# Chunk 0's q and k in two padded transfers on one DMA queue

## What was changed

Each half of the heads of chunk 0's q and k becomes one transfer of all 128 partitions with a piece of 4 KB each (512 KB with the padding rows, where two transfers of 160 KB were), both issued by SP's queue right behind the gates of chunk 0 and ahead of the later gates' rows. ScalarE's queue issues only the o gate and v in the opening. The layout of q and k in DRAM and in SBUF, now ordered by half and then by k and q, follows; the scores of chunk 0 take 64 rows with the padding instead of 40.

```diff
-        qk = sb(att, "qk_buf", [P, 2, 2, H, L])
+        qk = sb(att, "qk_buf", [P, 2, 2, 2, HU, L])
...
-        def load_qk0(engine, b, j):
-
-            heads = slice(HU * j, HU * (j + 1))
-            engine.dma_start(qk[half(b), 0, :, heads], qk_d[0, half(b), :, heads]).then_inc(qk0_in[j], 16)
...
             sp.dma_start(gates0[:], gates0_d).then_inc(gates0_in, 16)
+            for j in range(2):
+                sp.dma_start(qk[:, 0, j], qk_d[0, :, j]).then_inc(qk0_in[j], 16)
             sp.dma_start(gates_row[0:BH], gates_row_d).then_inc(gates_in, 16)
-            for j in range(2):
-                load_qk0(sp, 0, j)
-
-            sp.wait_ge(qk0_in[0], 16 * B)
+
+            sp.wait_ge(qk0_in[0], 16)
             load_w1(0)
...
-                nc.gpsimd.tensor_tensor(qdec[0:TWO], qk[0:TWO, c % 2, 1], qdec[0:TWO], ALU.mult).then_inc(qdec_ready, 1)
+                halves = qdec[0:TWO].rearrange("p (j x) t -> p j x t", x=HU)
+                nc.gpsimd.tensor_tensor(halves, qk[0:TWO, c % 2, :, 1], halves, ALU.mult).then_inc(qdec_ready, 1)
...
             act.dma_start(ogate[:], o_d[:, 0]).then_inc(o_in, 16)
-            for j in range(2):
-                load_qk0(act, 1, j)
             load_v(act, 0)
...
                 if c == 0:
-                    pe.wait_ge(qk0_in[j], 16 * B)
+                    pe.wait_ge(qk0_in[j], 16)
...
-                        rows = half(b, HALF if c else D)
-                        ins = nc.tensor.matmul(banks[:, s_bank(c, j, b), x * L:(x + 1) * L], qk[rows, c % 2, 0, h],
-                                               qk[rows, c % 2, 1, h], start=True, stop=True)
+                        rows = half(b, HALF)
+                        ins = nc.tensor.matmul(banks[:, s_bank(c, j, b), x * L:(x + 1) * L], qk[rows, c % 2, j, 0, x],
+                                               qk[rows, c % 2, j, 1, x], start=True, stop=True)
...
-    qk = np.pad(qk, ((0, 0), (0, 0), (0, HALF - D), (0, 0), (0, 0), (0, 0))).reshape(NCH, P, 2, H, L)
+    qk = np.pad(qk, ((0, 0), (0, 0), (0, HALF - D), (0, 0), (0, 0), (0, 0))).reshape(NCH, P, 2, 2, HU, L)
+    qk = qk.transpose(0, 1, 3, 2, 4, 5)
```

More of the change, by code:

```diff
@@ L930, in scores @@
                     for b in range(B):
-                        h = HU * j + x
-                        rows = half(b, HALF if c else D)
-                        ins = nc.tensor.matmul(banks[:, s_bank(c, j, b), x * L:(x + 1) * L], qk[rows, c % 2, 0, h],
-                                               qk[rows, c % 2, 1, h], start=True, stop=True)
+                        rows = half(b, HALF)
+                        ins = nc.tensor.matmul(banks[:, s_bank(c, j, b), x * L:(x + 1) * L], qk[rows, c % 2, j, 0, x],
+                                               qk[rows, c % 2, j, 1, x], start=True, stop=True)
                 ins.then_inc(s_ready, 1)
```

## The computation

```python
for t in range(S):                                   # attention
    m_new = np.maximum(f_gate[:, :, t] + m, i_gate[:, :, t])
    f_stab = np.exp(f_gate[:, :, t] + m - m_new)
    i_stab = np.exp(i_gate[:, :, t] - m_new)
    C = f_stab[..., None, None] * C + i_stab[..., None, None] * np.einsum('bhd,bhe->bhde', vt, kt)
    n = f_stab[..., None] * n + i_stab[..., None] * kt
    h_tilde = np.einsum('bhde,bhe->bhd', C, qt)
    denom = np.maximum(np.abs(np.einsum('bhd,bhd->bh', n, qt)[..., None]), 1.0)
    y[:, :, t] = sigmoid(o_gate[:, :, t]) * h_tilde / denom
x = y.transpose(0, 2, 1, 3).reshape(1536, 320)
x = ((x @ w_a) * (x @ w_b)) @ w_out                  # 320 -> 1536 -> 320
h = x @ w_in                                         # 320 -> 2048
out = np.maximum(0.01 * h, h) @ w_out2               # 2048 -> 320
```

## The kernel as it stood

| | before |
|---|---|
| time, median of 3 (lowest to highest) | 434.99 us (434.83 to 435.39) |
| the profiled execution's own time | 435.54 us |
| its span | 433.8 us |
| TensorE matmuls busy | 426.6 us (98%) |
| VectorE / ScalarE / GpSimd busy | 197.7 / 172.6 / 105.9 us |
| DMA over the span | 34.97 MB, mean 81 GB/s |
| granted TensorE clock | full in all slices |

### Profiler output for the unedited kernel

One profiled execution on the slowest core, in us unless ns is written; L12 is line 12 of the kernel. 1 busy time (PEld: TensorE's weight loads), 2 busy tenths in 40 slices (PEclk: granted clock), 3 DMA queues, 4 the chain that ended last, 5 costly groups with the idle time before them and its releaser, 6 DMA issues.

```text
span 433.8 us, 7404 instructions
## 1 busy us (share of the span) xinstructions
PE 426.6 (98%) x2943; PEld 376.9 (87%) x2943; DVE 197.7 (46%) x353; ACT 172.6 (40%) x353; POOL 105.9 (24%) x87
## 2 busy tenths in 40 slices
PE   7899999999999999999999999999999999999997
PEld 6699999999888878888888888999999999999996
DVE  5643757666274446425222226333343333433333
ACT  5677574643552632224222225333333333333332
POOL 1897933140140120069444420000000000000000
PEclk9999999999999999999999999999999999999999
DMA  6989226262070210060111110000010000010001
GB/s 182 379 330 370 109 89 239 72 258 71 0 256 3 70 63 2 1 233 2 66 68 66 66 35 0 2 0 2 0 63 0 2 0 2 20 42 0 2 1 60
DMA packets 11396, 34.97 MB, mean 81 GB/s; under 512 B 1354, under 2 KB 3338, under 8 KB 10082
## 3 DMA queue, kind: packets, MB, share of 16 engines
q1 hardware_dynamic: 10750, 33.34, 21.4%
q10 hardware_dynamic: 612, 1.16, 0.9%
HBM read 32.41 MB, written 2.05 MB: 79 GB/s over the span
## 4 chain that ended last, share of the span: by engine, by line
PE 92%; DMA 4%; ACT 1%; DVE 1%; issue 1%; SPq 0%; ACTq 0%; DVEq 0%
PE banks L1069 49%; PE banks L1107 19%; PE banks L1093 15%; PE banks L934 3%; PE banks L971 2%; DMA w_raw<-w 2%; DMA qk_buf<-qk 2%; PE banks L960 1%; PE banks L980 1%; DMA a_scratch<-a_cum 1%; PE banks L990 1%; PE banks L946 1%; ACT weights L551 0%; ACT y_transposed L569 0%; ACT hidden_high L643 0%
## 5 line engine op out<-in xcount | busy, mean ns | idle before, releaser
L1069 PE MATMUL banks<-x_parts,w_slots 128*128 128x512 f32 (+1 forms) x984 | 196.0, 350 | 0.4 <-ACT a_copy L636 0.3
L1069 PEld LDWEIGHTS banks<-x_parts,w_slots 128*128 128x128 f32 x984 | 158.7, 189 | 23.1 <-issue 0.8
L636 ACT ACTIVATE a_copy<-banks 128x512 f32<-128x512 f32 (+1 forms) x96 | 52.2, 543 | 132.4 <-PE banks L1069 132.2
L643 ACT ACTIVATE hidden_high<-banks 128x512 fp32r<-128x512 f32 (+1 forms) x96 | 52.3, 545 | 101.3 <-DVE banks L848 64.4
L857 DVE TENSOR_TENSOR hidden_low<-banks,hidden_high 128x512 fp32r<-128x512 f32 (+1 forms) x96 | 60.0, 625 | 62.3 <-ACT hidden_high L643 60.0
L848 DVE TENSOR_TENSOR banks<-banks,a_copy 128x256 f32<-128x256 f32 (+1 forms) x48 | 27.0, 563 | 85.4 <-PE banks L1069 78.0
L850 DVE SCALAR_TENSOR_TENSOR banks<-banks,a_copy 128x512 f32<-128x512 f32 x48 | 33.6, 699 | 69.8 <-ACT a_copy L636 69.8
L1093 PE MATMUL banks<-hidden_high,w_slots 128*128 128x256 f32 (+1 forms) x240 | 64.7, 343 | 0.0
L1107 PE MATMUL banks<-w_slots,hidden_high 128*128 128x320 f32 x216 | 47.8, 308 | 0.0
L1093 PE MATMUL banks<-hidden_low,w_slots 128*128 128x256 f32 (+1 forms) x144 | 47.4, 336 | 0.0
L1093 PEld LDWEIGHTS banks<-hidden_high,w_slots 128*128 128x128 f32 x240 | 41.3, 190 | 5.3 <-issue 0.6
(11 more groups left out here) (109 smaller groups left out, 336.0 us busy)
## 6 DMA issues: line engine op xcount, KB each, us to landing
w_raw<-w SPq DMA_DIRECT2D x12, 576.0 KB, 6.4
qk_buf<-qk SPq DMA_DIRECT2D x5, 1024.0 KB, 9.2
weights<-a_scratch SPq DMA_DIRECT2D x5, 1024.0 KB, 7.8
w_raw<-w SPq DMA_DIRECT2D x9, 352.0 KB, 2.7
w_raw_extra<-w SPq DMA_DIRECT2D x7, 352.0 KB, 5.6
tok_buf<-tok SPq DMA_DIRECT2D x6, 320.0 KB, 4.7
tok_buf<-tok SPq DMA_DIRECT2D x5, 336.0 KB, 3.1
o_gate<-og SPq DMA_DIRECT2D x5, 320.0 KB, 2.8
```

The source lines that it names most:

```text
L636: act.activation(acp[:, 0:t.size], banks[:, t.bank if t.layer else 0, 0:t.size], ACT.Identity).then_inc(copy_done, 1)
L643: act.activation(hh[:, t.n % 3, 0:t.size], banks[:, t.bank, 0:t.size], ACT.Identity).then_inc(high_done, 1)
L1069: ins = nc.tensor.matmul(banks[:, bank, 0:t.size], w, xs[:, xi, t.cols], start=(n == 0), stop=(n == len(terms) - 1))
```

## Forecast, written ahead of the run

TensorE was taken to hardly wait from 17.66 us on, so only the opening chain counted. VectorE's second multiply at 10.05 instead of 10.66 us left 0.6 us: 434.99 - 0.6 = 434.4 us, range 433.7 to 435.5 in 8 of 10 cases.

## Timing with the edit

The edit hardly moved the run time (+0.47%).

| | before | after |
|---|---|---|
| time, median of 9 runs each, on one chip (lowest to highest) | 435.14 us (434.42 to 435.83) | 437.26 us (436.17 to 438.08) |
| ratio after / before, 95% interval | | 1.0047 (1.0034 to 1.0061) |
| the profiled execution's own time | 435.54 us | 437.65 us |
| its span | 433.8 us | 435.9 us |

The kernel became slower, by 2.1 us in the medians and in the two profiled spans (435.9 - 433.8).

What follows compares the result with a forecast made beforehand.

Steps and rivals of the forecast that it cites:

- The scores can start at 7.25 us and end at 9.5: Opening, TensorE: chunk 0's score matmuls start at 7.25 us and end at about 9.5 instead of 10.57; at most 1.06 us won.
- The gates' rows land near 7.8 us: Opening, SP's queue: the later gates' rows, moved behind both halves of q and k, land near 7.8 us; VectorE's scan starts then.
- The rate behind the forecast: Opening transfers: an estimated 350 KB a us, after about 550 KB had moved by 4 us.
- The amount: Opening transfers: 1,888 KB instead of 1,504 KB, with 384 KB of padding added.
- The second multiply starts where the scan and the first multiply end: Opening, VectorE: scan ends at 9.35 us, first multiply at 10.05; the second starts there instead of 10.66, leaving 0.6 us.
- The weights are asked for earlier and do not limit: First projection's weights: asked for once the first half of q and k is there, so they come earlier and do not limit.
- the first premise: Projections, from 17.66 us on: TensorE hardly waits, so the change moves the end only by what it moves the opening chain.
- The way named to the other side: Opening at 240 KB a us: gates' rows land near 9.5 us, second multiply starts near 11.7, kernel takes 436.0 us.
- The gain that was hoped for: Opening: larger pieces on all 128 partitions bring VectorE's second multiply from 10.66 to 10.05 us, 0.6 us off the kernel.

## Review

### Why the prediction was wrong

**Main cause.** The change put the later gates' rows, 80 KB, behind all of chunk 0's q and k in one queue. They landed at 9.55 us, and VectorE runs its scan of them (1.54 us) before the opening multiplies. With only the rows moved back ahead of q and k the kernel took 435.09 us against 434.88 before (ratio 1.0005); as changed it took 437.26 against 435.14.

**The forecast was 434.4 us, the range 433.7 to 435.5; measured were 437.26 us.** The DMA view of the kernel after, 0 to 40 us in slices of 1 us:

```profile
GB/s 0 13 205 257 336 287 400 398 214 369 341 415 400 352 150 89 301 290 207 373 364 419 421 411 393 200 294 306 51 216 393 377 380 383 263 230 366 394 410 424
```

Step by step:

- "The scores can start at 7.25 us and end at 9.5": half right. They started at 7.60 us, as the first half had landed by 6.5 us and the gates' matmuls ended near 7.6, but the second half of q and k landed at 9.05 us, not near 7, so they ended at 10.3 us.
- "The gates' rows land near 7.8 us": this is the term that turned the sign. The rows could be used at 9.55 us. The rate behind the forecast, 350 GB/s, was good: from 4 to 8 us the profile shows 336, 287, 400 and 398. The amount was good too: about the 1,888 KB expected had been moved by 8 us (the slices up to there add up to 1,896). But what had been moved was not all of what stood first: in the records of single pieces the rows' own start from 7.4 to 8.4 us, while the first pieces of the weights start at 7.8, and the last of the rows' pieces ends at 8.7, some 0.8 us before the scan starts. Total bytes over the rate gives when the engines could be done with an amount, not when the last transfer of a queue is usable; here they lay 1.5 us apart.
- "The second multiply starts where the scan and the first multiply end": right as a mechanism. With 9.55 us it gives about 11.8 us; the trace has 11.6, 0.9 us later than before instead of 0.6 earlier.
- "The weights are asked for earlier and do not limit": wrong, and with it the first premise, that TensorE hardly waits once the projections run; here lies the second half of the loss in the profiled execution. The weights were asked for at 6.50 us instead of 8.28, but GpSimd got the first ones at 12.79 us instead of 12.45. SP's queue then waited 1.1 us for the scan before it could issue the next, and the DMA engines moved 120 GB/s at 14 to 16 us where they had moved 342. The next weights were issued at 14.30 us, against 14.14 before, so the head start of the first was gone. The gates' trip to DRAM and the weights behind it took 1.2 us longer, and TensorE waited 1.5 us near 41 us instead of 0.3. Why that trip took longer is not shown by the amount left to move: by the records of single pieces, the changed kernel had moved 6,174 KB without the padding when that trip was issued, and the kernel before 6,212.
- The way named to the other side, rows at 9.5 us and 436.0 us in all, had the opening's delay right, but it counted that alone: in the profiled execution 0.92 us is the opening and 1.18 us the later wait. And its landing time came out by luck: it was worked out with 240 KB a us, while the slices from 4 to 8 us have a mean of 355.

**What the runs show of the causes.** Order alone is not it: in the old kernel, with its small transfers on two queues, the rows behind SP's 320 KB cost nothing (434.94 us). The padding is not it: without the 384 KB, the order and the one queue kept, the kernel took 438.51 us, and with them, but the rows in front, 435.09. What stands ahead in the same queue is: giving batch 1's transfers back to ScalarE's queue in that kernel without padding brought 435.27 us. The Trainium skill, "DMA: Bandwidth & Descriptors", section "Queues, rings and completion order", states that the two queues have a ring each on the same 16 engines, each of which takes turns between them. The trace of that run agrees: the pieces of the rows, in SP's queue, start from 4.1 to 7.3 us, while batch 1's pieces, in the other queue, go on starting until 8.3 us.

That a late issue of the weights can make the later wait is shown in the kernel with the rows moved back in front: holding SP's queue for the opening multiplies took it from 435.09 to 438.15 us, with 47 GB/s at 16 to 18 us and 1.9 us of TensorE waits. But there the weights were issued 3.1 us late, in the changed kernel 0.9 us later than with the rows in front (14.30 instead of 13.42). In the changed kernel itself the split is less sure. Issuing one weight transfer ahead of the wait removed the later wait in the trace (span 434.5 instead of 435.9 us), but its times, 435.85 to 439.22 us, do not settle it. Three of the nine runs of the changed kernel lie at 436.2 to 436.4 us, about what the opening's delay alone would give, and six at 437.2 to 438.1. Five of these six have a mean granted TensorE clock of 0.995 or 0.996; the sixth is the profiled one, with 1.000 and the later wait. So the wait is seen in one execution of this kernel, and whether it or the clock parts the others was not shown: that spans and medians both give 2.1 us does not mean that every run loses it in the same way. With the rows moved back in front the clock was 0.999 or 1.000 in all ten runs.

**The gain that was hoped for.** Large padded pieces with the rows in front brought nothing that can be measured: 435.09 us. The profiled execution has its first projection 0.47 us earlier (17.19 us), but the landing of the first half varies by more than that from one execution to another (7.8 and 8.99 us from the same issues, in two kernels alike up to there).

### What to carry to other kernels

Before reordering a queue, list every transfer behind the moved one and the first instruction that needs it, on an engine that runs in order: a small transfer with an early user belongs ahead of a large one, or in another queue. Count what stands ahead per queue rather than over all queues, and count partitions, not only bytes. A queue that waits for an engine in the middle of a run of prefetches can turn a delay of that engine into a dry stretch for the DMA, which can come back as a second wait 25 us later (47 GB/s at 16 to 18 us and 1.3 us of TensorE's wait near 41 us, with SP's queue held for the opening multiplies). And look at the granted clock and the spread of the runs before a profile of one of them is taken to explain the median.

### What was not expected

- Without the padding, 640 KB in transfers of 40 partitions kept one queue about as long as 1,024 KB in transfers of 128: the rows behind them were usable at 9.79 us against 9.55.
- Batch 1's share of these transfers, 320 KB, cost 3.2 us in one queue with batch 0's (438.51 us) and next to nothing in the other (435.27 us). Of the 3.2 us, the profiled executions show 2.6 (437.66 and 435.05 us, with granted clocks of 1.000 and 0.999).
- The runs of the changed kernel differ more in mean granted TensorE clock: 0.995 or 0.996 in five of nine, 0.999 to 1.000 in the other four, and never below 0.999 in the 36 runs of the kernel before that stood beside the experiments. The profiled execution has 1.000 and is 2.1 us longer all the same. No profile shows where the clock fell in the others, so what it adds to the median is open.
